# Attention and expert kernel: GpSimd's low-part subtractions in two or four pieces each

**Profile.** The page is one execution under the profiler, slowest core; times in us unless marked ns, Lnnn a source line. Parts: engine busy times, 40 slices in busy tenths (PEclk is TensorE's granted clock), DMA queues, the critical chain, the costliest instruction groups (busy, mean ns, idle before and its releaser), DMA issues.

```text
span 1134.2 us, 21423 instructions
## 1 busy us (share of the span) xinstructions
PE 1022.6 (90%) x6617; PEld 890.8 (79%) x6618; DVE 592.8 (52%) x1495; ACT 334.4 (29%) x621; POOL 383.0 (34%) x282
## 2 busy tenths in 40 slices
PE   3889789879888999999999999999569999999994
PEld 2777677768777898988989989899458888888883
DVE  3999989999999654343433433334412222222321
ACT  2555555555555311112111111111112221222220
POOL 5433433352343201002020020100547757575640
PEclk9989989898999999999999999999779999999998
DMA  7644554536443425003030030000689787878620
GB/s 231 194 153 148 163 165 142 190 114 199 154 153 78 116 81 149 1 11 75 1 84 0 1 82 0 28 1 1 253 293 394 245 277 248 281 244 266 195 93 18
DMA packets 60928, 156.51 MB, mean 138 GB/s; under 512 B 10590, under 2 KB 22878, under 8 KB 56800
## 3 DMA queue, kind: packets, MB, share of 16 engines
q1 hardware_dynamic: 34688, 74.51, 20.9%
q0 software_dynamic: 23184, 76.05, 20.6%
q10 hardware_dynamic: 3024, 5.53, 1.4%
HBM read 139.78 MB, written 17.59 MB: 139 GB/s over the span
## 4 chain that ended last, share of the span: by engine, by line
PE 72%; DVE 16%; issue 7%; DMA 3%; POOL 1%; ACT 0%; SPq 0%; DVEq 0%; POOLq 0%; ACTq 0%
PE psum L702 17%; PE psum L710 16%; PE psum L844 11%; PE psum L824 11%; PE psum L608 6%; DVE prob L1016 5%; DVE rowmax_sb L1005 3%; PE psum L651 3%; PE psum L619 3%; DVE spread L1033 2%; PE psum L834 2%; DVE thr L1010 2%; PE psum L755 1%; PE psum L813 1%; DMA rows<-w_out 1%
## 5 line engine op out<-in xcount | busy, mean ns | idle before, releaser
L531 POOL TENSOR_TENSOR w_sb<-w_raw,w_sb 128x1024 f32 (+1 forms) x64 | 151.0, 2388 | 85.7 <-DMA w_sb<-w_experts 85.7
L1105 DVE TENSOR_TENSOR g<-psum,tanh 128x384 f32<-128x384 f32 x96 | 53.5, 557 | 232.2 <-ACT tanh L909 232.2
L875 ACT ACTIVATE prob<-psum,thr 128x576 f32<-128x576 f32 x144 | 106.9, 742 | 173.8 <-DVE thr L1010 173.8
L608 PE MATMUL psum<-klo,qst 128*128 128x288 f32 x320 | 113.4, 368 | 31.4 <-DVE prob L1016 16.4
L909 ACT ACTIVATE tanh<-psum 128x384 f32<-128x384 f32 x96 | 47.3, 492 | 292.0 <-PE psum L702 292.0
L702 PE MATMUL psum<-x_hi,win_hi 128*128 128x384 f32 x384 | 132.5, 345 | 0.6 <-DVE g L1105 0.6
L702 PE MATMUL psum<-x_hi,win_lo 128*128 128x384 f32 x384 | 129.2, 336 | 0.0
L702 PE MATMUL psum<-x_lo,win_hi 128*128 128x384 f32 x384 | 128.9, 336 | 0.0
L1005 DVE TENSOR_REDUCE rowmax_sb<-psum 128x1 f32<-128x576 f32 x144 | 108.9, 756 | 27.1 <-PE psum L608 26.9
L824 PE MATMUL psum<-w_sb,xt_hi 128*128 x368 | 118.8, 404 | 2.3 <-DVE xt_lo L1251 2.3
L507 POOL DMA_INDIRECT routed<-rows,slot x18 | 19.6, 1089 | 296.1 <-DVE slot L1175 292.5
(11 more groups left out here) (147 smaller groups left out, 1842.2 us busy)
## 6 DMA issues: line engine op xcount, KB each, us to landing
w_raw<-w_experts SPq DMA_DIRECT2D x64, 512.0 KB, 4.8
w_sb<-w_experts POOLq DMA_DIRECT2D x32, 1024.0 KB, 8.7
raw<-qk SPq DMA_DIRECT2D x16, 640.0 KB, 4.7
khi<-qk POOLq DMA_DIRECT2D x16, 640.0 KB, 5.3
qst<-qk POOLq DMA_DIRECT2D x16, 576.0 KB, 4.5
xr<-routed ACTq DMA_DIRECT2D x21, 257.0 KB, 5.9
raw<-qk SPq DMA_DIRECT2D x16, 288.0 KB, 3.9
x_t<-xpair SPq DMA_DIRECT2D x16, 288.0 KB, 2.2
```

What stands on the lines that cost most here:

```text
L531: pool.tensor_tensor(w_sb[:, columns(o + EW, CH)], raw_part[:, n * CH:n * CH + CH], w_sb[:, columns(o, CH)], ALU.subtract).then_inc(wlo_re ...
L608: last = pe.matmul(score[a][:, half, :], q_stationary(s, h, t), k[:, h, o:o + HALF], start=j == 0, stop=j == len(terms) - 1)
L875: act.activation(two(prob[g % 3][:, a * SEQ:a * SEQ + SEQ]), score[a], ACT.Exp, bias=thr[:, a, 1:2], scale=SCALE).then_inc(exp_ready, 1)
L1105: dve.tensor_tensor(g_sb[f % 2][:, :], hps[f % 2], tanh_sb[f % 2][:, :], ALU.subtract).then_inc(g_ready, 1)
```

**Starting point.**

| what | value |
|---|---|
| median time | 1136.04 us |
| profiled execution | 1134.2 us span |
| TensorE, VectorE, ScalarE, GpSimd busy | 1022.6, 592.8, 334.4, 383.0 us |
| GpSimd query subtractions L393, 64 x 1152 | 16, mean 2715 ns |
| GpSimd key subtractions L396, 128 x 1280 | 15, mean 2879 ns |
| GpSimd weight subtractions L422, 128 x 512 | 16, mean 1262 ns (14) and 1269 ns (2) |
| GpSimd token subtractions L482, 128 x 1536 | 6, mean 3497 ns |
| VectorE thresholds L1010 | 144, mean 274 ns; 0.22 us each where GpSimd is idle |

**Task.**

```python
scores = scale * np.matmul(q, k.transpose(0, 1, 3, 2))          # 4 x 8 x 576 x 576
scores = np.where(scores >= scores.max(-1, keepdims=True) - tau, scores, -1e9)
attn = softmax(scores)
x = (attn @ v) as 2304 x 512
h = x @ w_in                                                    # 512 x 2048
x = (h - np.tanh(h)) @ w_out
e = argmax(x @ w_gate)                                          # 8 experts
out = gate * sigmoid(x @ w_output_gate)[e] * (relu(x @ w1[e]) @ w2[e])
```

**Patch.** The subtractions of queries and of keys become four each (per head, two halves), those of a weight piece two, those of a token block four (one for each 384 columns). The semaphore is raised by the last piece, as by the whole before. VectorE's key subtraction for the very first pair and GpSimd's subtractions for the experts' weights (L531) stay as they are.

```diff
             def split_q(it, s):
                 pool.wait_ge(raw_loaded[s], 32 * it + 32)
                 pool.wait_ge(qkhi_loaded[s], 32 * it + 32)
-                q_low = qst[s][HD:P, :].rearrange("p (a n) -> p a n", a=2)[:, :, 0:SEQ]
-                pool.tensor_tensor(q_low, raw[s][HD:P, 0:2 * SEQ].rearrange("p (a n) -> p a n", a=2), q_low, ALU.subtract).then_inc(qklo_ready[s], 1)
+                for a in range(2):
+                    for o in (0, HALF):
+                        q_low = qst[s][HD:P, a * KW + o:a * KW + o + HALF]
+                        last = pool.tensor_tensor(q_low, raw[s][HD:P, a * SEQ + o:a * SEQ + o + HALF], q_low, ALU.subtract)
+                last.then_inc(qklo_ready[s], 1)
 
             def split_k(it, s):
-                pool.tensor_tensor(klo[s][:, :, :], raw[s][:, 2 * SEQ:].rearrange("p (a n) -> p a n", n=KW),
-                                   khi[s][:, :, :], ALU.subtract).then_inc(qklo_ready[s], 1)
+                for a in range(2):
+                    for o in (0, KW // 2):
+                        r = 2 * SEQ + a * KW + o
+                        last = pool.tensor_tensor(klo[s][:, a, o:o + KW // 2], raw[s][:, r:r + KW // 2],
+                                                  khi[s][:, a, o:o + KW // 2], ALU.subtract)
+                last.then_inc(qklo_ready[s], 1)
...
             def split_win(it, s):
...
-                o = bass.ds(c * WCH, WCH)
-                pool.tensor_tensor(win_lo[:, o], win_raw[s][:, :], win_hi[:, o], ALU.subtract).then_inc(winlo_ready, 1)
+                for r in (0, WCH // 2):
+                    o = bass.ds(c * WCH + r, WCH // 2)
+                    last = pool.tensor_tensor(win_lo[:, o], win_raw[s][:, r:r + WCH // 2], win_hi[:, o], ALU.subtract)
+                last.then_inc(winlo_ready, 1)
...
             def split_x(k):
...
-                pool.tensor_tensor(x_lo[k % 2][:, :, :], x_lo[k % 2][:, :, :], x_hi[k % 2][:, :, :], ALU.subtract).then_inc(x_split, 1)
+                for c in range(DC):
+                    last = pool.tensor_tensor(x_lo[k % 2][:, c, :], x_lo[k % 2][:, c, :], x_hi[k % 2][:, c, :], ALU.subtract)
+                last.then_inc(x_split, 1)
```

**Predicted.** It took VectorE to set attention's pace, its small SBUF operations standing still during GpSimd subtractions. 15 us less loss, plus 3 for TensorE, less 1 back, made 17 us: 1119 us from 1136.04, range 1107 to 1131.

**Effect.** The edit saved 3.6% of the run time.

The kernel takes 1096.87 us (median of four, 1092.13 to 1102.51) where it took 1138.19 (median of four; the 1136.04 that the forecast starts from was that of three): the ratio is 0.9638, with a 95% interval of 0.9606 to 0.967. The profiled execution has a span of 1096.9 us.

A forecast was written before the change was run, and what follows sets the result against it.

The forecast's parts named there:

- The blocked operation gets in at the boundary between two subtractions: Attention: a waiting small VectorE operation on SBUF starts when one GpSimd subtraction ends, even if the next follows at once.
- The rival: Attention: next piece takes shared access first, loss stays 57% of 124 us, adding 10 us, 1146; slower by over 0.5%: 0.05.
- VectorE blocked for 37% of GpSimd's time, 15 us less than before: Attention: four operations a group lose 2.1 us in 5.75 of GpSimd pieces; the loss becomes 46 us instead of 61.
- Fewer long gaps of TensorE, after which it runs slower, give perhaps 3 us: Attention: with fewer long TensorE gaps, after which it runs slower, perhaps 3 us more are gained.
- Longer first subtraction and token blocks, 1 us back: First query subtraction and token blocks: cut in pieces they take longer and give back about 1 us.

**Why the forecast had the direction right and the size wrong.**

**The main cause.** The forecast was 1119 us, 1107 to 1131; the kernel took 1096.9. The change takes 40 us out of attention, in the profiled executions, in two parts. About 24 us are VectorE's small operations on SBUF (the copy into `spread`, the sum with epsilon, the thresholds): GpSimd's subtractions block them for 61.0 us in all before and 37.2 after. About 13 us are VectorE's idle time ahead of operations that need a result of TensorE, 32.2 us before and 19.0 after. Most of this second part is TensorE's clock, which falls less often once the copy isn't late: granted clock 0.91 before and 0.99 after, 15 half-clock stretches before and two after. In the kernel before, with only TensorE kept at work while it waits, 10.5 us of that idle time went. The rest, some 3 us of the 40, isn't assigned. The pieces of the queries and keys do it: with them alone, weights and token blocks whole, the kernel took 1101.5 us, against 1096.9 with all pieces and 1138.2 before.

**The blocked operation gets in at the boundary between two subtractions: right.** In the trace after, all 79 blocked operations of attention end within 0.09 us of the end of a subtraction. With query and key subtractions cut to 8 columns, the rest of the low parts left out, blocked time fell by a further 30.6 us and attention by 32.7, so blocked time is on the path nearly one for one. The rival, that the next piece always takes the access first, would have given 1146 us and is out.

**VectorE blocked for 37% of GpSimd's time, 15 us less than before: too small a gain.** The forecast had two operations of a group meet a piece midway and lose 0.4 us each, and two come right behind and lose 0.65 us each, in about 22 groups. The number of groups was right: 22 sums, 23 copies and 46 thresholds start during a subtraction. Their losses were smaller: 0.29 us a sum, 0.20 us a copy and 0.57 us a threshold, 37.2 us of about 123 us of subtractions, or 30%. The copy is the one furthest off: 9 of the 23 took 0.21 to 0.23 us, as when alone, and the others 0.28 to 0.78. In one group a threshold ended at a boundary, the reciprocal and the row maximum, which aren't blocked, ran for about as long as a piece (0.73 and 0.77 us), and the copy came just at the next boundary; in the next group the pieces were the weights' of 0.70 us, the copy came 0.02 us behind a boundary, and it lost 0.57 us. This term was 24 us, not 15.

**Fewer long gaps of TensorE, after which it runs slower, give perhaps 3 us: this is the step that failed most.** It was put at 3 without a row behind it, though VectorE's idle time ahead of its row maxima, 27.1 us, 26.9 of them ended by TensorE, stood in the profile. With whole subtractions and extra transposes that keep TensorE at work while it waits, blocked time stayed at 61.4 us, waiting fell by 10.5, and attention ended 11.4 us sooner (1130.8 us in all, 6.5 less than the kernel before by the medians, as the stages behind attention took longer). That shows 10 to 11 us of attention for the clock, where 3 were forecast; in the change itself the waiting fell by 13.2, and how much of the 2.7 beyond is the clock too stays open.

**The gain doesn't come in step with the number of pieces, which the forecast had no term for.** With two pieces for queries and keys the kernel took 1133.6 us, only 5 less than before by the medians: blocked time fell by 8.4 us, but TensorE's clock stayed at 0.92 and waiting rose by 1.7. Four pieces gave the clock back as well. With two pieces and extra transposes the clock stayed low too (0.93, 1136.1 us): they shortened TensorE's waits for the copy, but 11 of the 12 falls came within 2 us after a wait of 1.72 us for a mask. With four pieces TensorE has no idle stretch of over 1.3 us left from 24 us on; with two it has 21. So the waits for masks are the likely reason with two pieces; no run filled them.

**Longer first subtraction and token blocks, 1 us back: not to be told from the spread.** What follows the last threshold took 764.1 us instead of 761.3, but 760 to 771 in the seven kernels, in no order of the pieces, so a cost of 1 us can't be seen in it.

**What to carry to other kernels.**

When a stage is bound by VectorE, look at the mean of its smallest operations in the profile against their minimum. Here a 128x2 operation with a mean of 498 ns and a minimum of 157 was waiting for a GpSimd instruction to end. Try that instruction in pieces, and more than one size: a further start costs 0.16 us here, pieces of 0.8 us gave 41 us and pieces of 1.4 to 1.5 us only 5. Price the engine behind it as well: what TensorE's slow clock costs the bounding engine is part of the idle time in the row of the next operation that waits for a matmul. Only a part, as 16.0 us of 32.2 stayed here with the clock at full speed.

**What the runs showed of the hardware.**

- VectorE's operations differ in whether a GpSimd subtraction blocks them. A 128x128 copy, a 128x2 sum with a constant and a 128x2 operation on two SBUF tensors took up to 2.2, 2.6 and 1.3 us instead of 0.22, 0.16 and 0.22. The 128x576 reductions from PSUM (756 ns before, 752 after), the masks on PSUM and SBUF (809 and 808) and the reciprocals (158 and 156) kept their time.
- TensorE's granted clock fell to half (1.2 GHz of 2.4) after an idle 3.5 us and a second wait of 1.4 us, and stayed there for some 3 us of steady work. It also fell behind shorter waits: 8 of the 15 times in the kernel before behind waits of at most 2.6 us, and 13 times in the kernel with two pieces, where no wait was above 2.5 us. With 22 transposes in 3.6 us of otherwise idle time it didn't fall there.
- A subtraction cut in four takes GpSimd 3.1 us instead of 2.6 (queries, medians) and 3.35 instead of 2.87 (keys), from the first start to the last end: about 0.15 to 0.16 us for each further start. Part of that may be waiting for VectorE.
